# Top-k attention, an MLP and a mixture of experts in one kernel: two low-part subtractions change their place

**Profile.** The page is one execution under the profiler, slowest core; times in us unless marked ns, Lnnn a source line. Parts: engine busy times, 40 slices in busy tenths (PEclk is TensorE's granted clock), DMA queues, the critical chain, the costliest instruction groups (busy, mean ns, idle before and its releaser), DMA issues.

```text
span 793.7 us, 13910 instructions
## 1 busy us (share of the span) xinstructions
PE 681.2 (86%) x4660; PEld 575.6 (73%) x4660; DVE 516.8 (65%) x1101; ACT 470.7 (59%) x886; POOL 396.7 (50%) x437
## 2 busy tenths in 40 slices
PE   2476788998888989989898988929999999999993
PEld 1355666876676868868687766718999899899893
DVE  5999877886565978879789504563545555555520
ACT  5787766775875867757676654643535535535511
POOL 3599799776756675666667564410112112012022
PEclk9976889999999999999999999957999999999998
DMA  9587369765635675755856689836176375385322
GB/s 328 209 307 285 121 262 381 289 277 187 261 122 163 242 269 221 303 209 202 322 208 279 248 324 356 347 110 223 42 238 182 125 249 165 127 263 153 125 34 33
DMA packets 41905, 174.40 MB, mean 220 GB/s; under 512 B 11056, under 2 KB 12080, under 8 KB 35760
## 3 DMA queue, kind: packets, MB, share of 16 engines
q1 hardware_dynamic: 37472, 163.81, 55.7%
q0 software_dynamic: 4384, 9.98, 5.6%
HBM read 147.26 MB, written 45.73 MB: 243 GB/s over the span
## 4 chain that ended last, share of the span: by engine, by line
PE 58%; DVE 14%; POOL 7%; ACT 7%; issue 7%; DMA 6%; ACTq 0%; SPq 0%; DVEq 0%; POOLq 0%
PE bank L1126 11%; PE ps_scores L1112 9%; PE bank L973 8%; DVE top L393 7%; DVE rest L401 6%; PE bank L1112 6%; PE bank L937 4%; PE bank L1131 4%; PE bank L914 3%; PE bank L942 3%; DMA q_raw<-q_rows_dram 3%; PE ps_scores L859 3%; PE bank L898 2%; POOL expo L1572 2%; PE bank L1094 1%
## 5 line engine op out<-in xcount | busy, mean ns | idle before, releaser
L393 DVE MAX8 top<-rest 128x8 f32<-128x576 f32 x216 | 152.4, 747 | 0.0
L1572 POOL TENSOR_TENSOR expo<-scores,expo 128x576 f32<-128x576 f32 x72 | 102.6, 1425 | 98.2 <-ACT scores L1200 98.1
L1709 POOL DMA_INDIRECT out_dram<-ye,xe x24 | 42.8, 1782 | 217.4 <-ACT ye L1480 212.5
L393 DVE MAX8 top<-scores 128x8 f32<-128x576 f32 x72 | 53.7, 752 | 80.6 <-ACT scores L1163 55.3
L401 DVE MATCH_REPLACE8 rest<-top,rest 128x576 f32<-128x576 f32 x144 | 105.9, 743 | 0.0
L973 PE MATMUL bank<-w_out_high,g_parts 128*128 128x512 f32 x288 | 99.9, 409 | 0.0
L1126 PE MATMUL bank<-w_hi,he_t 128*128 128x512 f32 x256 | 91.9, 400 | 0.0
L584 DVE TENSOR_TENSOR w_lo<-raw,w_hi 128x1024 fp32r<-128x1024 f32 x64 | 77.9, 1225 | 19.5 <-ACT w_hi L1422 18.4
L937 PE MATMUL bank<-w_in_parts,x_t 128*128 128x512 f32 x272 | 75.6, 424 | 7.2 <-DMA w_in_parts<-w_parts_dram 4.3
L914 PEld LDWEIGHTS bank<-v,prob_t 128*64 128x64 f32 (+1 forms) x1440 | 58.0, 146 | 28.1 <-issue 12.5
L859 PE MATMUL ps_scores<-k_parts,q_high 128*128 128x288 f32 x160 | 59.6, 384 | 20.9 <-ACT scores L1163 9.7
(11 more groups left out here) (192 smaller groups left out, 1607.5 us busy)
## 6 DMA issues: line engine op xcount, KB each, us to landing
w_in_parts<-w_parts_dram SPq DMA_DIRECT2D x32, 2048.0 KB, 8.0
raw<-w_dram SPq DMA_DIRECT2D x64, 512.0 KB, 10.9
x_sorted_dram<-x_sorted_dram SPq DMA_DIRECT2D x7, 2570.0 KB, 14.9
w_parts_dram<-w_in_parts SPq DMA_DIRECT2D x4, 2048.0 KB, 9.1
q_raw<-q_rows_dram SPq DMA_DIRECT2D x18, 256.0 KB, 6.5
xe<-x_sorted_dram SPq DMA_DIRECT2D x8, 514.0 KB, 4.6
w_in_raw<-w_in_dram SPq DMA_DIRECT2D x4, 1024.0 KB, 8.5
w_out_raw<-w_out_dram SPq DMA_DIRECT2D x4, 1024.0 KB, 15.9
```

What stands on the lines that cost most here:

```text
L393: nc.vector.max(dst, src).then_inc(chain if r < ROUNDS - 1 else dve_top, 1)
L1572: nc.gpsimd.tensor_tensor(expo[:, n % 4, :], scores[:, n % SBUFS, :], expo[:, n % 4, :], ALU.mult).then_inc(pool_prob, 1)
```

**Starting point.**

| what | before |
|---|---|
| time, median of 3 (lowest to highest) | 795.7 us (791.5 to 798.12) |
| profiled execution: its own time, its span | 795.44 us, 793.7 us |
| TensorE (PE) busy | 681.2 us (86%) |
| DVE busy | 516.8 us (65%) |
| ACT busy | 470.7 us (59%) |
| POOL busy | 396.7 us (50%) |
| mean granted TensorE clock | 0.933 |
| `w_out_low` on POOL, 8 times, 128x1024 | 2368 ns each, median; starts 58.5 to 126.8 us |
| `x_t` low on DVE, 9 times, 128x512 | 674 ns each, median; starts 81.1 to 474.7 us |

**Computes.**

```python
# attention over q, k, v (2 batches, 8 heads, 576 tokens, head size 64)
scores = scale * np.matmul(q, k.transpose(0, 1, 3, 2))
kth = np.partition(scores, -32, axis=-1)[..., -32:-31]
scores = np.where(scores >= kth, scores, -1e9)
attn = softmax(scores); x = attn @ v             # 1152 tokens x 512
# MLP, d_ff = 2048
h = x @ w_in
g = np.maximum(h, 0.0) + alpha * np.minimum(h, 0.0)
x = g @ w_out
# mixture of experts: top 2 of 8 by noisy gates, each relu(x @ w1[e]) @ w2[e], weighted and added
```

**Change tried.**

`low_x(blk - 1)` no longer stands behind the third pair's search. It is issued inside that search, behind the two MAX8 of its second round. Four of the eight low parts of `w_out` (pieces 2 to 5) are made on DVE, one behind each pair of block 1, and no longer on POOL; TensorE waits for both engines' semaphores before the second layer of block 0.

```diff
-W_LOW_AT = {6: 0, 7: 1, 8: 2, 9: 3, 10: 4, 11: 5, 16: 6, 17: 7}
+W_LOW_AT = {6: 0, 7: 1, 16: 6, 17: 7}
+W_LOW_AFTER = {4: 2, 5: 3, 6: 4, 7: 5}
...
+            def low_w_out(c):
+                dve.wait_ge(act_w_high, c + 1)
+                at = slice(c * 2 * MODEL, (c + 1) * 2 * MODEL)
+                nc.vector.tensor_tensor(w_out_low[:, at], w_out_raw[:, at], w_out_high[:, at].bitcast(F32),
+                                        ALU.subtract).then_inc(dve_w_low, 1)
+
-            def topk_pair(tile, n, pairs, mixed=False):
+            def topk_pair(tile, n, pairs, mixed=False, x_of=None):
...
                         nc.vector.max(dst, src).then_inc(chain if r < ROUNDS - 1 else dve_top, 1)
+                    if r == 1 and x_of is not None:
+                        low_x(x_of)
                     if r == ROUNDS - 1:
                         break
...
             def one_block(blk, first=False, mixed=False, after_mixed=False):
                 for pair in range(PAIRS):
-                    topk_pair(HEADS * blk + 2 * pair, 2 * pair, PAIRS * blk + pair, mixed)
+                    topk_pair(HEADS * blk + 2 * pair, 2 * pair, PAIRS * blk + pair, mixed,
+                              blk - 1 if pair == 2 and not first else None)
+                    if isinstance(blk, int) and PAIRS * blk + pair in W_LOW_AFTER:
+                        low_w_out(W_LOW_AFTER[PAIRS * blk + pair])
                     if pair == 1 and after_mixed:
                         row_sums(blk - 1, 0)
                     if pair == 1 and not first:
                         row_sums(blk - 1, 1)
-                    if pair == 2 and not first:
-                        low_x(blk - 1)
...
                 if isinstance(j, int) and j == 0:
-                    pe.wait_ge(pool_w_low, 2 * c + 2)
+                    pe.wait_ge(pool_w_low, 2 if c < 3 else 4)
+                    wait(pe, dve_w_low, min(2 * c, 4))
```

More of the change, by code:

```diff
@@ L273, in moe_program @@
         pool_w_low = sem("pool_w_low")
+        dve_w_low = sem("dve_w_low")
         act_h1 = sem("act_h1")
@@ L372, in _, with low_x @@
         def _(dve):
-            def topk_pair(tile, n, pairs, mixed=False):
+            def low_x(j):
+                dve.wait_ge(act_xt, j + 1)
+                nc.vector.tensor_tensor(x_t[:, 1, :, :].rearrange("p k n -> p (k n)"), ps_t[:, :],
+                                        x_t[:, 0, :, :].rearrange("p k n -> p (k n)").bitcast(F32),
+                                        ALU.subtract).then_inc(dve_xt, 1)
+            def low_w_out(c):
[4 more added lines that the diff above has]
+            def topk_pair(tile, n, pairs, mixed=False, x_of=None):
                 pair = n // 2
```

**Estimate beforehand.** The prediction took TensorE to set the pace from block 2 to block 8, with one wait per block for x^T's low part. Sum: 795.7 - 18 (wait) - 3 (clock) - 1 (`w_out`) = 773.7, predicted 774 us, range 764 to 788.

**After the run.** New time over old: 0.9636, so faster.

The kernel with the change took 766.11 us (median of 4, 764.87 to 768.67), beside 795.93 us for the kernel before: a ratio of 0.9636 with a 95% interval of 0.9588 to 0.9684. The forecast was 774 us, with 764 to 788 us as its range. Both kernels were later run again, and took 763.86 and 795.71 us (ratio 0.9603, 0.9555 to 0.965).

A forecast was written before the change was run, and what follows sets the result against it.

The forecast's parts named there:

- The wait for the low part of x^T: Blocks 2 to 8, before the low-part matmuls: TensorE idles 21.2 us over eight blocks; 18 us counted as gained.
- The clock: Blocks 2 to 8: some clock dips following the wait should go too, about 3 us, estimated from granted clock 0.97.
- Delay of the third pair: Each block's third-pair search: top comes about 1.6 us later (0.9 waiting for ACT, 0.67 subtraction), mostly absorbed.
- The rival in which the search sets the pace of every block: 1.6 us later per block and 4.9 us in block 1 delay TensorE; about 800 us; slower by over 1%: 0.05.
- `w_out`'s low parts on DVE: Block 1: four pieces take 9.5 us from POOL, give DVE about 4.9 us; 0 to 2 us gained, 1 counted.

**Why the prediction was right, and what it had wrong.**

The main cause of the measured gain is that TensorE no longer waits for the low part of x^T: the wait and the slow clock behind it cost the kernel before about 35 us. With that part of the change alone the kernel took 761.25 us beside 796.82 us.

The wait for the low part of x^T. The prediction counted 18 of the 21.2 us of TensorE's idle time that end with this subtraction. Mechanism and size were right. Three blocks in the middle of the kernel are alike, each taken from one high-part cast of x^T to the next. In them 48 us became 43.3 us, no wait before the low-part matmuls was left, and TensorE was busy for 49.95 of 50 us in a window there. With the earlier low part of x^T alone, TensorE's idle time fell by 18.4 us over the whole kernel. In the full change it fell by 14.4 us net: the matmuls of the first layer waited 5.3 us for POOL's low parts of `w_in`, where they had waited 3.0 us in the kernel before and in the kernel with x^T's part alone. The reason that the prediction gave for counting less than 21.2 us, DVE at 41.8 us per 48 us block, was misread: 41.8 us is of a window of 50 us, and of a block of 48.28 us DVE was busy for 40.13 us.

The clock. The prediction added "about 3 us" for the dips behind the wait. This is the term that was mis-sized: TensorE did the same 4660 matmuls in 16.2 us less busy time, and in 16.9 us less with x^T's part alone. In the like blocks each wait of about 3 us was followed by a stretch at 1.2 GHz, and a block had 1.85 us more busy time. Most of it could be had from the rows before: the granted clock of 0.97 over a window of 50 us is a loss of 0.03 x 50 = 1.5 us, about 12 us over eight blocks, an estimate. Two runs show that it belongs to the wait. With 13 repeated matmuls put where TensorE had waited, and the subtraction as late as before, the clock stayed at 1.00 in the like blocks and the kernel took 786.43 us, 10.4 us less than without them. With the subtraction issued about 1.3 us before its old place, the wait was 1.64 us, the clock stayed at 1.00, and blocks of 48 us became blocks of 45.2 us, with 781.99 us in all.

Delay of the third pair. The prediction put it at 1.6 us, of which 0.9 us is DVE's waiting for ACT in the middle of the search, and said that it would be absorbed. DVE's wait was 0.90 us in the block shown. In the three like blocks TensorE had almost no idle time left (0.12 us in the first), so the delay did not reach it. DVE still waited 7.1 us for scores there, of 21.6 us before; the blocks are 14.4 us shorter together, which is where the rest went. The rival in which the search sets the pace of every block is refuted by the blocks of 43.3 us.

`w_out`'s low parts on DVE. The prediction counted 1 us gained; it is a loss. The move alone, with x^T's low part left where it was, took 803.18 us beside 796.82 us. The step that failed is "both are on the chain there, so I count 0 to 2 us gained": it netted two engines' busy times over 60 us. In the kernel before, the chain that ended last runs through DVE's search from 60 us until TensorE gets the low part of x^T at 82 us, with DVE busy for 20.00 of 20 us from 60 to 80 us, and reaches POOL only at 89.54 us, when the last of the four moved pieces had been done since 85.85 us. The four subtractions pushed the searches back, the fourth pair's from 81.74 to 86.14 us, and POOL's 9.5 us came back as 12.1 us more of waiting. A part of the 6.4 us is that one of the subtractions stood ahead of x^T's low part in this kernel, which it doesn't in the change. Once the low part of x^T comes early, with `w_out` as before, POOL's pieces do stand in the chain. But with the four low parts made on no engine DVE's search took their place in it from 71.58 us on, so the relief of POOL was worth only 2.5 us, and the four subtractions on DVE cost 5.0 to 6.0 us. With the change DVE is busy for 56.67 of the 60 us from 60 to 120 us, where it had 51.20 us. POOL does such a piece in 2.37 us and DVE in 1.21 us; the Trainium skill ("GPSIMD Engine Reference", 3.1 Elementwise) has the same ratio for a two-input operation, 1.96, and here too it is 1.96. That the faster engine does it in half the time was no gain, because it was the one without time to spare. Inside the full change the times alone don't size the loss: 766.11 and 763.86 us with it, 761.25 us without it, from runs that were not side by side. The profiles put it at 2.5 to 3.5 us, leaving out one block whose length went with the clock by chance.

The sum: the forecast of 774 us lay 8 us high. Measured by the profiles with x^T's part alone and with the full change, chance included, it had 13.9 us too little for the clock (3 for 16.9), 0.4 us too little for the wait (18 for 18.4), and 1 us gained for `w_out` where the two spans lie 4.7 us apart the other way (758.4 and 763.1). The error in the clock is larger than the miss, and that the time came within 8 us is in part because the loss of `w_out` worked against it.

**What to carry to other kernels.**

A wait of TensorE is to be priced with the clock behind it: one minus the granted clock, times the length of the stretch, is the extra cost, and it goes when the wait goes. A short operation that TensorE needs should not queue behind a long row of another's work on an in-order engine; of the three places tried here the earliest, where its input had just come, was the best, though the engine then stood still for 0.9 us. Work is moved to an engine that has idle time in that very stretch, however much faster the other engine would be.

**What the runs showed of the hardware.**

TensorE's clock fell from 2.4 to 1.2 GHz behind the waits of 2.78 to 3.10 us in the middle of the kernel before, and with the subtraction 1.3 us earlier five waits of 1.45 to 1.89 us left it at 2.4 GHz. A wait of 2.07 us in block 4 (here the stretch from the third to the fourth cast of x^T) had a dip of the clock behind it in three profiles (both of the change, and the one without the four low parts) and none in the profile with x^T's part alone, with the same instructions around it. The length of one wait does not settle it: in the profile without the four low parts the clock also fell to 0.50 at about 221 us, behind a wait of 0.72 us that follows two of about 1 us, and there too the profile with x^T's part alone stayed at 1.00 through the same waits. What decides between these cases is open.

The same 386 or 387 matmuls of block 4, with 6.84 to 6.87 us of idle time each time, took 54.23 us in the profile without a dip, and 55.81, 57.00 and 58.75 us in the three with dips. So a part of a kernel that has waits of this size can differ by up to 4.5 us with nothing in its own code to account for it, and a difference of that size between two versions wants more than two profiles.

Work that is thrown away can pay: 13 repeated matmuls a block, 3.27 us of TensorE's time in the block shown, made the kernel 10.4 us faster, because they kept the clock at 2.4 GHz in the blocks where it had fallen. It is the poorer cure: taking the wait away gave 35.6 us.
